# Attention and two gated layers: one scheme for the block sums, a bank for tile 10, early near scores, four copies on VectorE

### Which function is being tuned?

```python
k_sum = k.reshape(B, H, nb, 32, D).max(axis=3)
v_sum = v.reshape(B, H, nb, 32, D).mean(axis=3)
scores_l = scale * q @ k.T                       # kept where |i - j| < 16
scores_s = scale * q @ k_sum.T + log(32)
a = softmax(concat([masked(scores_l), scores_s]))
x = a @ concat([v, v_sum])                       # 1536 tokens x 512
y = (silu(x @ w_gate) * (x @ w_val)) @ w_out     # inner width 1536
h = y @ w_in                                     # inner width 2048
out = where(h <= -1, h, where(h >= 1, 0, (h + 1)**2 / 4)) @ w_out2
```

### Which lines change?

The keys of batch 0 are loaded in four pieces of 14, 14, 12 and 8 groups of 16 positions (three of 16 before), the last one behind the first queries, and tile 0 takes its near scores ahead of the wait for the maxima. Both batches' value sums are now formed by one function with 48 matmuls of 128 columns, and written to one tile `v_sum`; ScalarE copies those of batch 1 in four instructions, and one transfer places them. Tile 10's transpose gets bank `AT1`, the others keep `X1`. The probabilities of tiles 1, 3, 5 and 7 are copied by VectorE. At the hand-over from batch 0 to the products the orders on ScalarE and VectorE change, and the first two maxima of batch 1 come one before each of the first two splits. In the first units `w_lo_b(1)` and the mask of tile 12 move behind `c22(0)`.

```diff
+KSPLIT = (0, 14, 28, 40, 48)
+KPIECES = len(KSPLIT) - 1
+TRANS_DVE = (1, 3, 5, 7)
-        trans_ps = quads(X1)
+        def first_trans_ps(s):
+            return quads(AT1 if s == LAST_A - 2 else X1)
...
+        def copied(s):
+            n = sum(c <= s for c in TRANS_DVE)
+            return (prob_t_dve, n) if s in TRANS_DVE else (prob_t_ready, s + 1 - n)
...
-                for j in range(4):
-                    late, y = divmod(j, 2)
-                    n = P - WIN - VHALF if late else VHALF
-                    row = WIN + late * VHALF
-                    part_of = v_part[BLOCK * j:BLOCK * j + n].unsqueeze(1).to_broadcast([n, 4, DM // 2])
-                    sp.dma_start(v_a[row:row + n, :, y * (DM // 2):(y + 1) * (DM // 2)], part_of).then_inc(v_late_sums, 16)
+                sp.dma_start(v_a[WIN:], v_sum[WIN:].unsqueeze(1).to_broadcast([P - WIN, 4, DM])).then_inc(v_late_sums, 16)
...
-            for c in range(3):
+            for c in range(KPIECES - 1):
                 load_k_raw(0, c)
             load_q(0)
+            load_k_raw(0, KPIECES - 1)
...
             load_w(3)
+            place_late_sums()
             load_late(7)
-            place_late_sums()
...
                 if s == 0:
-                    pe.wait_ge(k_sum_ready, 3)
...
+                    pe.wait_ge(k_raw_loaded[0][0], 16)
+                near = k_raw[:, QT // SUB * s:QT // SUB * s + WSUBS], 0, WIN
+                far = k_sum[:, 0], WIN, COLS
+
+                order = ((0, near), (1, near), (0, far), (1, far)) if s == 0 else ((0, near), (0, far), (1, near), (1, far))
+                for i, (x, (k, lo, hi)) in enumerate(order):
+                    if s == 0 and i == 2:
+                        pe.wait_ge(k_sum_ready, KPIECES)
...
             first_transposes(LAST_A - 3)
+            first_transposes(LAST_A - 2)
             first_values(8)
-            first_transposes(LAST_A - 2)
+            first_transposes(LAST_A - 1)
             first_values(9)
-            first_transposes(LAST_A - 1)
...
 # ScalarE
+                for done in v_first_sums:
+                    act.wait_ge(done, 16)
+                for j in range(4):
+                    last = nc.scalar.activation(v_sum[WIN:, j * QUARTER:(j + 1) * QUARTER],
+                                                v_sum_ps[1][BLOCK * j:BLOCK * j + BLOCK, 0:QUARTER], ACT.Copy)
...
             for s in range(LAST_A):
-                if s >= 3:
-                    copy_trans(s - 3, trans_ps)
+                if s >= 3 and s - 3 not in TRANS_DVE:
+                    copy_trans(s - 3, first_trans_ps(s - 3))
                 exponentials(s)
...
+            copy_trans(LAST_A - 3, first_trans_ps(LAST_A - 3))
+            x_part_hi(0, X_B11)
+            copy_trans(LAST_A - 2, first_trans_ps(LAST_A - 2))
             first_copy_out(3)
-            copy_trans(LAST_A - 3, trans_ps)
-            x_part_hi(0, X_B11)
-            copy_trans(LAST_A - 2, trans_ps)
             x_part_hi(0, X_B21)
-            copy_trans(LAST_A - 1, trans_ps)
+            copy_trans(LAST_A - 1, first_trans_ps(LAST_A - 1))
             first_copy_out(4)
+            w_hi_a(1)
             first_copy_out(5)
-            w_hi_a(1)
...
 # VectorE
+                if k == 0 and m == X_B21:
+                    dve.wait_ge(attn_done, 9)
...
                 mask_scores(s)
+                if s - 3 in TRANS_DVE:
+                    copy_trans(s - 3, first_trans_ps(s - 3))
...
             inverses(LAST_A - 1)
+            key_maxima(1, 0)
             x_part_lo(0, X_B11)
+            key_maxima(1, 1)
             x_part_lo(0, X_B21)
-            key_maxima(1, 0)
-            key_maxima(1, 1)
             w_lo_a(1)
             x_sum(0, 0)
+            c11(0)
             x_sum(0, 1)
-            c11(0)
+            x_sum(0, 2)
             x_part_lo(0, X_T2)
+            key_maxima(1, 2)
             x_part_lo(0, X_T1)
-            x_sum(0, 2)
-            key_maxima(1, 2)
+            x_sum(0, 3)
             x_part_lo(0, X_T3)
-            x_sum(0, 3)
             x_part_lo(0, X_B22)
             x_part_lo(0, X_T4)
...
                     if r:
                         c22(u - 1)
+                    if late and r == 1:
+                        w_lo_b(u)
+                        mask_scores(LAST_A)
```

More of the change, by code:

```diff
@@ L34 @@
 VCH = S // P
+KSPLIT = (0, 14, 28, 40, 48)
+KPIECES = len(KSPLIT) - 1
 RING = 4
 SEL0 = WIN + (VCH - 1) * (P // BLOCK)
-VHALF = NB // 2
 MASKS = 3
@@ L161, in build @@
         v_sum = at("v_sum", 193536, [DM])
-        v_part = at("v_part", 195584, [DM // 2])
         masked = at("masked", 197632, [2, PAIRS, COLS])
@@ L227, in key_blocks @@
         def key_blocks(b, c):
-            subs = k_raw[:, 1 + 16 * c:17 + 16 * c] if b == 0 else k_raw_b[c][:].rearrange("p (n a j) -> p n a j", a=PAIRS, j=SUB)
-            i, j = divmod(8 * c, SUB)
-            return k_sum[:, b, i, :, j:j + 8], subs.rearrange("p (n c) a j -> p a n c j", c=BLOCK // SUB)
+            if b == 0:
+                lo, hi = KSPLIT[c], KSPLIT[c + 1]
+                subs = k_raw[:, 1 + lo:1 + hi]
+            else:
+                lo, hi = 16 * c, 16 * c + 16
+                subs = k_raw_b[c][:].rearrange("p (n a j) -> p n a j", a=PAIRS, j=SUB)
+            return lo // 2, hi // 2, subs.rearrange("p (n c) a j -> p a n c j", c=BLOCK // SUB)
         def qk_count(pr):
@@ L251, in build @@
         filled = sem("filled")
-        k_raw_loaded = [[sem(f"k_raw_loaded{b}{c}") for c in range(3)] for b in range(B)]
+        k_raw_loaded = [[sem(f"k_raw_loaded{b}{c}") for c in range(KPIECES if b == 0 else 3)] for b in range(B)]
         sel_ready = sem("sel_ready")
@@ L271, in build @@
         prob_t_ready = sem("prob_t_ready")
+        prob_t_dve = sem("prob_t_dve")
         attn_done = sem("attn_done")
@@ L370, in load_k_raw @@
                 if b == 0:
-                    lo, hi = 16 * c + (c > 0), 16 * c + 17 + (c == 2)
+                    lo, hi = KSPLIT[c] + (c > 0), KSPLIT[c + 1] + 1 + (c == KPIECES - 1)
                     sp.dma_start(k_raw[:, lo:hi].rearrange("p n a j -> p (n a j)"),
@@ L381, in load_v_tok @@
                 for c in range(VCH // 2):
-                    pair = slice(c, VCH, VCH // 2) if b else slice(2 * c, 2 * c + 2)
+                    pair = slice(2 * c, 2 * c + 2)
                     sp.dma_start((v_tok_a, v_tok_b)[b][:, pair], src[:, pair]).then_inc(v_tok_loaded[b][c], 16)
@@ L423, in load_qk @@
                 if pr < 10:
-                    sp.wait_ge(k_sum_ready, 6)
+                    sp.wait_ge(k_sum_ready, KPIECES + 3)
                     sums = k_sum[:, 1].rearrange("p c a j -> p (c a j)")
@@ L529, in _, with value_sums @@
         def _(pe):
-            def first_value_sums():
-                pe.wait_ge(sel_ready, 1)
+            def value_sums(b):
+                if b:
+                    pe.wait_ge(masked_ready, LAST_A - 1)
+                    pe.wait_ge(*copied(LAST_A - 1))
+                else:
+                    pe.wait_ge(sel_ready, 1)
                 for i in range(VCH):
                     if i % 2 == 0:
-                        pe.wait_ge(v_tok_loaded[0][i // 2], 16)
+                        pe.wait_ge(v_tok_loaded[b][i // 2], 16)
                     c0 = SEL0 - i * (P // BLOCK)
                     for j in range(4):
-                        last = nc.tensor.matmul(v_sum_ps[0][BLOCK * j:BLOCK * j + BLOCK, 0:QUARTER], sel[:, c0:c0 + BLOCK],
-                                                v_tok_a[:, i, j * QUARTER:(j + 1) * QUARTER],
+                        last = nc.tensor.matmul(v_sum_ps[b][BLOCK * j:BLOCK * j + BLOCK, 0:QUARTER], sel[:, c0:c0 + BLOCK],
+                                                (v_tok_a, v_tok_b)[b][:, i, j * QUARTER:(j + 1) * QUARTER],
                                                 start=i == 0, stop=i == VCH - 1)
[L541 to L553, removed]
                 last.then_inc(v_sum_done, 1)
@@ L562, in first_scores @@
                 if s == 0:
-                    pe.wait_ge(k_sum_ready, 3)
[L564 to L571, removed]
+                    pe.wait_ge(k_raw_loaded[0][0], 16)
[5 more added lines that the diff above has]
+                        pe.wait_ge(k_sum_ready, KPIECES)
+                    for half, row in ((0, 0), (1, 1), (1, 0), (0, 1)):
+                        a = pair_at(2 * row + x, half)
+                        rows = slice(row * D, row * D + D)
+                        last = nc.tensor.matmul(dst[half * QT:half * QT + QT, row, x * COLS + lo:x * COLS + hi],
+                                                q[rows, r, a], k[rows, :, a], start=True, stop=True)
                 last.then_inc(scores_done, 1)
@@ L603, in values @@
                     if pr == FIRST:
-                        pe.wait_ge(v_late_sums, 64)
-                pe.wait_ge(prob_t_ready, s + 1)
+                        pe.wait_ge(v_late_sums, 16)
+                pe.wait_ge(*copied(s))
                 for x in range(2):
@@ L640, in p1 @@
```

(55 more changed lines are left out.)

### What does the profiler show before the change?

The page is one execution under the profiler, slowest core; times in us unless marked ns, Lnnn a source line. Parts: engine busy times, 40 slices in busy tenths (PEclk is TensorE's granted clock), DMA queues, the critical chain, the costliest instruction groups (busy, mean ns, idle before and its releaser), DMA issues.

```text
span 596.0 us, 10664 instructions
## 1 busy us (share of the span) xinstructions
PE 575.7 (97%) x3960; PEld 538.0 (90%) x3960; DVE 454.3 (76%) x902; ACT 363.5 (61%) x734; POOL 83.8 (14%) x80
## 2 busy tenths in 40 slices
PE   3888999999999999999999999999999999999997
PEld 3766899999999999999999999998888999988886
DVE  5769788777586668888686668998998679979833
ACT  4986888889745465555545456665664456655532
POOL 3940331233300012222200000000000000000000
PEclk9999999999999999999999999999999999999999
DMA  9996634262121012223122112321211413012112
GB/s 331 229 308 184 175 116 127 78 196 71 37 71 54 35 38 75 79 76 133 62 72 60 48 36 71 124 89 53 69 57 35 149 65 123 2 50 73 56 53 107
DMA packets 31535, 57.64 MB, mean 97 GB/s; under 512 B 3196, under 2 KB 6012, under 8 KB 31484
## 3 DMA queue, kind: packets, MB, share of 16 engines
q1 hardware_dynamic: 31484, 56.96, 30.0%
HBM read 52.23 MB, written 3.15 MB: 93 GB/s over the span
## 4 chain that ended last, share of the span: by engine, by line
PE 91%; DVE 3%; ACT 3%; issue 1%; DMA 1%; POOL 0%; SPq 0%; ACTq 0%; DVEq 0%; POOLq 0%
PE ps L621 47%; PE ps L767 22%; PE ps L733 17%; PE ps L611 2%; PE ps L591 1%; ACT prob_s L883 1%; PE ps L584 1%; DMA k_raw<-k_t_dram 1%; PE ps L570 1%; DVE k_sum L1156 1%; DVE x_lo L1218 1%; DVE t_first L1211 1%; ACT x_hi L925 1%; DVE masked L1173 0%; PE ps L741 0%
## 5 line engine op out<-in xcount | busy, mean ns | idle before, releaser
L621 PE MATMUL ps<-x_hi,w_hi 128*128 128x384 f32 x560 | 190.5, 340 | 2.6 <-DVE part L1256 1.0
L621 PE MATMUL ps<-x_lo,w_hi 128*128 128x384 f32 x560 | 187.5, 335 | 0.0
L621 PE MATMUL ps<-x_hi,w_lo 128*128 128x384 f32 x560 | 187.4, 335 | 0.0
L621 PEld LDWEIGHTS ps<-x_hi,w_hi 128*128 128x128 f32 x560 | 105.1, 188 | 7.5 <-issue 3.2
L621 PEld LDWEIGHTS ps<-x_hi,w_lo 128*128 128x128 f32 x560 | 105.2, 188 | 0.1
L621 PEld LDWEIGHTS ps<-x_lo,w_hi 128*128 128x128 f32 x560 | 105.1, 188 | 0.0
L1003 ACT ACTIVATE wout_hi<-wout_raw 128x512 fp32r<-128x512 f32 x56 | 35.3, 631 | 92.4 <-PE ps L767 50.2
L767 PE MATMUL ps<-wout_hi,hid_lo 128*128 128x512 f32 x192 | 74.8, 389 | 0.0
L767 PE MATMUL ps<-wout_lo,hid_hi 128*128 128x512 f32 x192 | 74.8, 389 | 0.0
L767 PE MATMUL ps<-wout_hi,hid_hi 128*128 128x512 f32 x192 | 74.7, 389 | 0.0
L1279 DVE TENSOR_TENSOR wout_lo<-wout_raw,wout_hi 128x512 fp32r<-128x512 f32 x56 | 39.4, 703 | 40.4 <-ACT wout_hi L1003 40.2
(11 more groups left out here) (122 smaller groups left out, 898.9 us busy)
## 6 DMA issues: line engine op xcount, KB each, us to landing
w_raw<-w_dram SPq DMA_DIRECT2D x80, 256.0 KB, 3.0
wout_raw<-w_dram SPq DMA_DIRECT2D x56, 256.0 KB, 2.6
out_dram<-y_out SPq DMA_DIRECT2D x12, 256.0 KB, 2.1
v_s<-v_rows_dram SPq DMA_DIRECT2D x6, 384.0 KB, 8.9
v_a<-v_rows_dram SPq DMA_DIRECT2D x6, 384.0 KB, 3.9
v_tok_a<-v_rows_dram SPq DMA_DIRECT2D x3, 512.0 KB, 7.9
k_raw_b<-k_t_dram SPq DMA_DIRECT2D x3, 512.0 KB, 4.6
v_tok_b<-v_rows_dram SPq DMA_DIRECT2D x3, 512.0 KB, 8.2
```

The costliest lines, as they stand in the source:

```text
L621: last = nc.tensor.matmul(dst, lhs, rhs, start=start and kk == 0 and i == 0, stop=kk == 1 and i == 2, skip_group_check=not start)
```

### What were the times without the change?

| What | Value |
|---|---|
| median of three runs | 602.92 us |
| the profiled execution's own time | 597.77 us |
| its span | 596.0 us |
| PE / DVE / ACT / POOL busy | 97% / 76% / 61% / 14% |
| PE idle in the whole span | 20.3 us |
| PE idle from 0 to 10 us | 8.58 us |
| PE idle from 10 to 70 us | 8.54 us |
| PE idle from 70 to 300 us | 0 us |
| 10 to 20 us: PE, DVE, ACT busy | 8.33, 7.84, 8.77 us |
| 20 to 30 us: PE, DVE, ACT busy | 8.06, 6.41, 9.59 us |
| 35 to 40 us: PE, DVE, ACT busy | 3.75, 1.85, 4.97 us |
| 40 to 45 us: PE, DVE, ACT busy | 4.29, 4.97, 2.74 us |
| 50 to 55 us: PE, DVE, ACT busy | 4.17, 4.96, 3.17 us |
| DMA from 35 to 45 us | 391 to 392 GB/s |
| granted clock of PE, every stretch to 300 us | 1.00 |

### What happened to the run time?

New time over old: 0.9959, so close to no change.

| | before | after |
|---|---|---|
| median | 600.56 us (22 runs, 598.02 to 604.42) | 598.29 us (22 runs, 595.94 to 600.78) |
| ratio after to before | | 0.9959 (95%: 0.9942 to 0.9976) |
| profiled execution, its span | 597.77, 596.0 us | 598.34, 596.5 us |

The change is worth 2.3 to 2.5 us. The three runs of before that stood ahead of the prediction (median 602.92 us) lay high in the spread of the 22. The two profiled executions tell the opposite of the medians: the one of before (597.77 us) was faster than each of its 22 timed runs, the one of after (598.34 us) is a middling one. So stretches have to be compared, not spans.

The account below looks back on a forecast made before the run. TensorE was taken to set the time, busy throughout from 70 us, so only its earlier idle time counted. The chain's 2.0 + 0.4 us, with start and tiles needed but not added, gave 600.5 us, range 598.9 to 602.5.

Parts of the forecast that it names:

- The gain: Whole kernel: chain 2.0 + 0.4 us, put at 2.4 us with losses and the c22 term.
- The level: Whole kernel's time: predicted 600.5 us, range 598.9 to 602.5.
- The start: First scores and maxima of batch 0: shorter last piece and 16 earlier matmuls, net about 0.6 us earlier.
- the 0.5 that was set down: Start: cost of the last keys landing behind 256 KB of queries, 0.5 us from 390 GB/s.
- The tiles: Batch 0's tiles from 20 us: four copies of 0.48 us leave ScalarE's chain, 1.9 us; VectorE has room.
- products from 38 us on: End of the tiles: a second bank frees the last transposes, first products at about 38 instead of 40.69 us.
- The chain: VectorE at the hand-over: first key piece of batch 1 at about 36 us, chain starts some 2 us earlier.
- about 0.4 us of waits: VectorE's chain at the hand-over: its reordering takes out about 0.4 us of waits.
- The first c22: First unit on VectorE: c22 no longer behind a mask and a weight split, perhaps 0.3 us.
- The way to no gain: Hand-over: VectorE stands at the first maximum until about 38.5 us, delaying first split and products; time about 603.5 us.

Follow-up runs that it names:

- the first four experiments: Changed kernel with one part undone each, ratios to the kernel before: start 0.9944, four copies 0.9969, hand-over 0.9996, order in the first units 0.9959.

### Why was the prediction right in the direction and wrong in the level and the split?

The main cause, shown: the hand-over from batch 0's tiles to the first products, where VectorE now takes one key maximum of batch 1 ahead of each of its first two splits, and TensorE transposes tiles 10 and 11 earlier. With this part put back as it was, alone, the kernel took 0.9996 of the time before (0.9974 to 1.0018) where the whole change takes 0.9959; added alone, with the value sums in the new scheme, it took 0.9976 (0.9954 to 0.9999). From the first product to ScalarE's table load for silu the time fell from 22.87 to 21.03 us, and behind that load every kernel of this study needs 532.3 to 532.5 us. Of these 1.84 us the hand-over is 1.3 to 1.4 and the new order in the first units 0.4 to 0.5. The 0.4 to 0.6 us that the times show beyond them lie ahead of the first product and were not resolved.

- **The gain.** 2.4 us were forecast, from 602.92 to 600.5 us. Measured are 0.41% of 600.56 us, 2.5 us. That the size holds is luck in good part. Of its two terms the larger, a chain that starts 2.0 us earlier, did not come; the smaller, 0.4 us for the reordering, was 1.3 us in the trace of the hand-over added alone (21.55 for 22.87 us) and 1.4 us where it was put back alone (22.46 for 21.03).
- **The level.** The range of 598.9 to 602.5 us stood on a median of three runs, 602.92 us. The kernel before has a median of 600.56 us over 22 runs, and the changed one 598.29, below the range. The step that failed is taking 602.92 us as the starting point: three runs of a kernel that spreads over 598.0 to 604.4 us did not fix it to 2 us. The forecast gain taken from 600.56 us would have given 598.2. The profiled execution of the same kernel, at 597.77 us, already lay 5 us below that median, twice the gain.
- **The start, "about 0.6 us earlier".** It gave nothing that the times resolve: the first mask began at 9.89 to 10.06 us in the five traces with the new start and at 10.05 to 10.17 in the three with the old one, and with the start put back alone the ratio was 0.9944, no worse. The last maximum was 0.53 us shorter, but its keys were awaited until 8.47 us where the reduction before began at 7.21. The 256 KB of queries ahead of them and a fourth piece cost 1.26 us, not the 0.5 that was set down; at 390 GB/s the queries alone are 0.67 us.
- **The tiles, "1.9 us leave ScalarE's chain", and products from 38 us on.** The first product came at 43.11 us, and in no trace of a kernel with the copies on VectorE before 41.88. With the copies put back on ScalarE alone the time was 0.9969 of before, so by the ratios they are worth 0.6 us, unresolved; the first product came 1.5 us later then (44.60 us), so some of the 1.9 us may be there. With the old order in the first units, and no stretch at the lower clock, it came at 41.88 us; with the hand-over alone, also without one, at 43.08. Two things stood in the way in the profile of the changed kernel. TensorE reached its full pace only at about 18 us (12.5 before), and fell to the lower clock again from 38 to 42 us. And the multiplications of the last tiles on GpSimd stand behind sums of the second unit's weights, which landed at 34.03 us (the same sum began at 32.25 us before, at 34.72 with the start put back, where TensorE then stood 2.43 us for tile 9). These weights are issued behind the value sums, and those took 2.64 us with the slow matmuls, 1.49 before. That an earlier arrival of the weights would give back the 1.9 us was not tried.
- **The chain, "some 2 us earlier", and "about 0.4 us of waits".** The first keys of batch 1 were awaited until 38.91 us, not 36, so VectorE's chain began no earlier than the 38.10 us of before. Its reordering was under-sized instead. The first maximum now fills the time in which the first split waits for ScalarE, 1.32 us before, and both maxima are over before the first product begins (42.12 and 43.11 us), where they followed its start before. From the first product to the end of the last split of the first inputs it took 11.4 us in all five kernels with VectorE's new order and 12.8 to 13.6 us in the three with the old one: 1.3 us at least. The prediction had read this wait of 1.32 us and counted only part of it.
- **The first c22, "perhaps 0.3 us".** The first unit's c22, a sum of products on VectorE, no longer stands behind a mask and a weight split. With the old order in the first units the ratio stayed at 0.9959; the traces give it 0.4 to 0.5 us of the stretch (21.54 for 21.03 us with it put back, 22.46 for 22.87 with it and without the hand-over). Not resolved by the times.
- **The way to no gain.** The keys came even later than it assumed, at 38.91 us for 38.5, but so did the end of batch 0's tiles (last inverse at 38.56 us, 36.78 before), so the maximum ahead of the first split waited for them 0.34 us only. With the start put back it waited 1.67 us, and that kernel was still faster than before (0.9944).

What stays open: how the hand-over's gain divides between VectorE's order and the earlier transposes of tiles 10 and 11. With VectorE's order alone put back the stretch grew by 2.2 us to 23.22, more than with the whole hand-over put back (22.46), so by the traces the transposes gain nothing without the order. But there the second split also waited 0.60 us for TensorE, which is a cost of combining the old order with the new transposes, and the ratio over all runs was 0.9969 (0.9947 to 0.9990) against 0.9959, which does not confirm a loss. VectorE's order without the earlier transposes was not tried.

### What carries over to other kernels?

When an engine's list is full over a stage, look at the idle time just ahead of the stage's first item, and put there what waits for nothing of that stage: the hand-over with a maximum of 1.2 us in a hole of 1.3 us gained 1.4 us here by the times, and 1.9 us taken off the engine that looked full gained 0.6 us, which the times don't resolve. Before crediting work that is taken off a busy engine, look for the next engine in the tile's chain that stands behind a transfer. And where runs of one kernel spread wider than the gain, fix the level by many runs, and compare stretches between marks of the traces rather than the spans of two profiles.

### What did the runs show of the hardware?

The executions of one kernel spread by 5 to 6 us (before 598.0 to 604.4, changed 595.9 to 600.8), and in the kernel before about half of it goes with TensorE's mean granted clock. While TensorE had work, its falls all lie in the first 45 us of the eight traces. Of 35 runs of the kernel before beside the first four experiments, the 13 with a mean granted clock of 0.9985 or more have a median of 599.43 us, and the seven at 0.994 one of 602.52. In the traces the clock falls to its lower level (1.2 GHz) for some microseconds after TensorE had been little busy: 0.60 us of the two before the fall in the changed kernel, then 0.57 granted from 38 to 42 us, and four transposes of 1.09 instead of 0.6 us. It comes at another place in each kernel's trace (33 to 36 us with the copies on ScalarE, 39 to 42 with the start put back) or in none, as in the profile of before. Nor does every such lull bring it: with the hand-over alone TensorE was busy for 0.37 of the two microseconds from 30 to 32 us, and the granted clock stayed at 1.00. The Trainium skill, "TensorE: Matmul & The Clock Gate", Part 1, says that the throttled state is the default and activity releases it, and that the number of slow matmuls at a kernel's start varies from run to run. The traces agree as far as they go, each being of another kernel: the first transposes took 0.63 us in two of the eight, one of a kernel with the old start and one with the new, and 1.08 to 1.09 us in the six others, among which are both starts too.

The granted clock in the records was 1.00 at 14.41 us too, where the same four transposes took 1.09 us; the duration of a known group of matmuls was the better clock. The same page warns, under "Seeing it yourself", that clock-gate events in a trace have been seen to be unreliable, and here they were at the start.
